# An attention and two-MLP kernel: the first pair's cluster assignment split by head, filler matmuls at the start, the first tokens' squares summed on GpSimd, the last output steps ordered tile by tile

**Trace summary.** How to read it: one execution, slowest core, us unless ns; L and a number is a source line. 1 busy time by engine, 2 the same in 40 slices (tenths; PEclk the granted TensorE clock), 3 DMA queues, 4 the chain that set the end, 5 groups by cost and what they waited for, 6 DMA issues and landing times.

```text
span 810.4 us, 11628 instructions
## 1 busy us (share of the span) xinstructions
PE 783.7 (97%) x3769; PEld 604.8 (75%) x3769; DVE 510.0 (63%) x881; ACT 341.3 (42%) x590; POOL 204.2 (25%) x151
## 2 busy tenths in 40 slices
PE   2799999999999999999999999999999999999997
PEld 1566666676657888788888888878888888878885
DVE  1667777757866555576776545476775554566664
ACT  4366776667663323243334322243334222233331
POOL 5299999987871000000000200000000000000000
PEclk9999999999999999999999999999999999999999
DMA  4244344441424222222234232222224323122321
GB/s 154 78 108 124 83 123 121 115 109 42 115 67 159 85 103 78 77 79 105 85 122 158 99 106 86 70 78 104 92 103 148 138 78 116 52 79 103 104 90 52
DMA packets 38006, 80.82 MB, mean 100 GB/s; under 512 B 6232, under 2 KB 10328, under 8 KB 37968
## 3 DMA queue, kind: packets, MB, share of 16 engines
q1 hardware_dynamic: 37776, 80.26, 31.1%
q10 hardware_dynamic: 192, 0.10, 0.1%
HBM read 62.98 MB, written 3.15 MB: 82 GB/s over the span
## 4 chain that ended last, share of the span: by engine, by line
PE 94%; ACT 1%; DVE 1%; DMA 1%; SPq 1%; issue 1%; ACTq 0%; POOL 0%; DVEq 0%; POOLq 0%
PE psum L993 8%; PE psum L999 8%; PE psum L994 8%; PE psum L847 8%; PE psum L837 6%; PE psum L1011 5%; PE psum L1012 5%; PE psum L1026 5%; PE psum L1027 5%; PE psum L1017 5%; PE psum L1031 5%; PE psum L822 4%; PE psum L972 4%; PE psum L973 4%; PE psum L977 4%; PE psum L825 4%
## 5 line engine op out<-in xcount | busy, mean ns | idle before, releaser
L602 DVE TENSOR_REDUCE m_half<-psum 128x1 f32<-128x384 f32 x192 | 104.4, 557 | 60.9 <-PE psum L837 60.5
L415 ACT ACTIVATE p_all<-psum 128x384 f32<-128x384 f32 x192 | 87.6, 487 | 63.6 <-PE psum L825 61.6
L993 PE MATMUL psum<-x_hi,q 128*128 128x512 f32 x288 | 112.3, 390 | 0.0
L344 POOL TENSOR_TENSOR acc<-acc,p_all 128x768 f32<-128x768 f32 x60 | 110.0, 1833 | 8.3 <-ACT p_all L415 4.2
L994 PE MATMUL psum<-x_hi,k 128*128 128x512 f32 x288 | 112.1, 389 | 0.0
L741 DVE TENSOR_TENSOR acc<-p_all,psum 128x512 f32<-128x512 f32 x36 | 24.7, 687 | 126.2 <-ACT p_all L525 126.2
L475 ACT ACTIVATE q<-raw 128x512 fp32r<-128x512 f32 x84 | 53.2, 633 | 109.2 <-PE psum L1031 68.6
L837 PE MATMUL psum<-k,q 80*128 80x384 f32 x192 | 76.7, 407 | 13.7 <-DMA k<-rows_t 9.5
L525 ACT ACTIVATE p_all<-psum 128x512 f32<-128x512 f32 x36 | 21.6, 599 | 159.6 <-PE psum L999 159.6
L675 DVE TENSOR_TENSOR k<-raw,q 128x512 fp32r<-128x512 f32 (+1 forms) x84 | 76.7, 914 | 0.6 <-ACT q L469 0.6
L999 PE MATMUL psum<-x_lo,q 128*128 128x512 f32 x288 | 77.0, 389 | 0.0
(11 more groups left out here) (122 smaller groups left out, 1451.8 us busy)
## 6 DMA issues: line engine op xcount, KB each, us to landing
raw<-w_dram SPq DMA_DIRECT2D x132, 256.0 KB, 2.9
raw<-w_dram SPq DMA_DIRECT2D x36, 512.0 KB, 3.6
raw<-qk_dram SPq DMA_DIRECT2D x8, 768.0 KB, 4.4
vv<-v_dram SPq DMA_DIRECT2D x8, 384.0 KB, 3.4
k<-k SPq DMA_DIRECT2D x8, 384.0 KB, 3.5
q<-lo SPq DMA_DIRECT2D x8, 384.0 KB
x_t<-x_h SPq DMA_DIRECT2D x32, 96.0 KB, 2.2
out_dram<-p_all SPq DMA_DIRECT2D x12, 256.0 KB, 2.4
```

The costliest lines, as they stand in the source:

```text
L344: g.tensor_tensor(acc[h % 2][:], first[:], p_of(h, i)[:], ALU.add).then_inc(added, 1)
L415: s.activation(p_of(h, kt)[:, HALF * e:HALF * e + HALF], psum[:, n % NS, 0:HALF], ACT.Exp, scale=SCALE).then_inc(exped, 1)
L602: d.tensor_reduce(m_half[:, w // 2, w % 2:w % 2 + 1], ps_max[w % NM], AX.X, ALU.max).then_inc(max_taken, 1)
L993: t.matmul(bank, wi_hi[par][:, q], x_hi[:, c, :], start=(c == 0), stop=False)
```

**Timings so far.**

| what | before |
|---|---|
| median of 3 runs | 814.41 us (813.13 to 815.0) |
| the profiled execution | 812.39 us, its span 810.4 us |
| granted TensorE clock, mean | 0.998 |
| busy: PE, VectorE, ScalarE, GpSimd | 97%, 63%, 42%, 25% |
| one row-maximum reduction (VectorE) | 557 ns mean |
| one sum of 768 columns (GpSimd) | 1833 ns mean |

**Reference program.**

```python
q_assign = np.argmax(np.einsum('bhsd,hcd->bhsc', q_n, c_n), axis=-1)
k_assign = np.argmax(np.einsum('bhsd,hcd->bhsc', k_n, c_n), axis=-1)
mask = q_assign[:, :, :, None] == k_assign[:, :, None, :]
scores = np.where(mask, scale * np.matmul(q, k.transpose(0, 1, 3, 2)), -1000000000.0)
attn = np.exp(scores - np.max(scores, axis=-1, keepdims=True))
attn = attn / (np.sum(attn, axis=-1, keepdims=True) + 1e-09)
x = np.matmul(attn, v)                     # then (B, H, S, D) -> (B*S, H*D)
# first MLP, 512 -> 1536 -> 512
xn = x / np.sqrt(np.mean(x * x, axis=-1, keepdims=True) + 1e-06) * rms_g
g = xn @ w_gate
x = (g * (1.0 / (1.0 + np.exp(-g))) * (xn @ w_val)) @ w_out
# second MLP, 512 -> 2048 -> 512
r = np.maximum(x @ w_in, 0.0)
out = (s * (r * r) + b) @ w_out
```

**Patch.**

- The first pair is assigned head by head: head 0 and head 1 have matmul groups, VectorE steps and rows of their own (`first_clusters`, `first_turned` to `first_rows`); VectorE does what GpSimd did, and the rows and keys of head 0 are placed ahead of those of head 1. The second pair's `cluster_max` moves ahead of the maxima of head 0.
- TensorE runs matmuls whose result is not used (`keep_running`): 5 of 512 columns after the first cluster matmuls, 17 after the second pair's, and 768 columns ahead of each maximum matmul of head 0 but the first.
- GpSimd sums the four squares of the first tokens in head 13, so that TensorE multiplies one sum by ones (4 matmuls) rather than four parts (16 matmuls). This, the root and the normalisation move from heads 10 to 13 to head 14, rounding from head 14 to 15.
- In the last step of each MLP the low-half matmuls are interleaved with the high-half ones, so that each output tile ends by itself; the copies start tile by tile, and ScalarE issues the last store.

The diff, cut to its core:

```diff
+            def place_first_pair():
+                sp.wait_ge(rounded, 1)
+                sp.dma_start(k1[0][0:D, 0].bitcast(F32), k2[0][D:P, 0].bitcast(F32)).then_inc(placed_first[0], DMA)
+                for i in range(2):
+                    sp.wait_ge(first_dve, F_ROWS[i])
+                    for g in range(NG):
+                        sp.dma_start(q1[0][D:D + NCL, i, TG * g:TG * g + TG].bitcast(F32),
+                                     rows_t[32 * g:32 * g + NCL, i]).then_inc(placed_first[i], DMA)
+
...
-                pool.wait_ge(rounded, N_RND * G + (4 if i else 1))
+                pool.wait_ge(rounded, N_RND * G + (4 if i else 1 if G else 2))
+                if G == 0:
+
+                    pool.wait_ge(first_dve, F_BELOW_FIRST[1])
                 if i == 0 and G > 0:
...
             def add_squares(gr, c):
                 pool.wait_ge(sq_act, DT * gr + c + 1)
...
                 else:
-                    pool.wait_ge(sq_pool, 3 * (gr - 1) + c - 1)
+                    pool.wait_ge(sq_pool, 3 * gr + c - 1)
                 g.tensor_tensor(sq[:], xn[:, 0, :] if c == 1 else sq[:], xn[:, c, :],
                                 ALU.add).then_inc(sq_pool, 1)
...
+                if h == 13:
+                    add_squares(0, 1)
                 if live(h):
                     add(h, 3)
-                if h % 2 == 1 and pairs:
+                if h == 13:
+                    add_squares(0, 2)
+                if h % 2 == 1 and pairs and G > 0:
                     below_first(G)
                 if live(h):
                     add(h, 4)
+                if h == 13:
+                    add_squares(0, 3)
+                if live(h):
                     add(h, 5)
...
             s.activation(cen_n[:, 1:2], cen_n[:, 0:1], ACT.Sqrt).then_inc(cen_act, 1)
+            s.activation(warm[:], cen_n[:, 0:1], ACT.Exp)
             act.wait_ge(const_dve, 1)
...
-            s.activation(warm[:], cen_n[:, 0:1], ACT.Exp)
...
-                p, what, i = G % 2, (0, 1, 1, 0, 2, 2)[n], (0, 0, 1, 1, 0, 1)[n]
+
+                p, what, i = G % 2, ((0, 1, 1, 0, 2, 2) if G else (1, 0, 2, 0, 1, 2))[n], (
+                    (0, 0, 1, 1, 0, 1) if G else (0, 0, 0, 1, 1, 1))[n]
...
+            def place_key_rows(i):
+                act.wait_ge(first_dve, F_ROWS[i])
+                for g in range(NG):
+                    act.dma_start(k1[0][D:D + NCL, i, TG * g:TG * g + TG].bitcast(F32),
+                                  rows_t[32 * g + NCL:32 * g + 2 * NCL, i]).then_inc(placed_first[i], DMA)
+
+            round_heads(0, 0)
+            round_heads(0, 1)
+            first_sign(0)
+            round_heads(0, 2)
+            first_hot(0)
+            first_sign(1)
+            place_key_rows(0)
+            round_heads(0, 3)
+            first_hot(1)
+            round_heads(0, 4)
+            act.wait_ge(rounded, 5)
+            act.dma_start(k1[0][0:D, 1].bitcast(F32), k2[0][D:P, 1].bitcast(F32)).then_inc(placed_first[1], DMA)
+            round_heads(0, 5)
+            place_key_rows(1)
...
-                    if h == 11 and kt == 2:
+                    if h == 14 and kt == 3:
                         root(0)
-                    if h == 14 and kt < 2:
+                    if h == 15 and kt < 2:
                         round_x(0, 2 * kt)
                         round_x(0, 2 * kt + 1)
...
+                wait(act, stored, g * 4 * DMA)
+                act.wait_ge(o_done, 3 * g + 2)
+                s.activation(o_sb[1], psum[:, 5, :], ACT.Copy).then_inc(o_act, 1)
                 act.wait_ge(outs_done, g * ST + ST)
-                for r in (0, 2):
-                    wait(act, stored, g * 4 * DMA)
-                    s.activation(o_sb[r], psum[:, 4 + r, :], ACT.Copy).then_inc(o_act, 1)
+                s.activation(o_sb[3], psum[:, 7, :], ACT.Copy).then_inc(o_act, 1)
+                act.wait_ge(o_act, 2 * g + 2)
+                act.dma_start(out[g * 4 + 3], o_sb[3]).then_inc(stored, DMA)
...
             d.memset(den_t[:, :, 32:33], EPS_SUM).then_inc(const_dve, 1)
+
+            dve.wait_ge(const, 3)
+            d.tensor_copy(x_hi[:, 0, :], ones[:, 0:1].broadcast_to([P, G_TOK])).then_inc(still_set, 1)
...
+                d.tensor_reduce(col_of_head(cl_max, i), of_head(cl_t, i), AX.X, ALU.max).then_inc(first_dve, 1)
+
+            def first_below(i):
+                dve.wait_ge(first_dve, F_BELOW[i] - 1)
+                d.tensor_tensor(of_head(cl_d, i), of_head(cl_t, i),
+                                col_of_head(cl_max, i).unsqueeze(2).broadcast_to(head_wide),
+                                ALU.subtract).then_inc(first_dve, 1)
+
+            def first_ranked(i):
+                dve.wait_ge(first_act, F_SIGN[i])
+                d.tensor_tensor(of_head(cl_w, i), of_head(cl_s, i), ramp[:].unsqueeze(1).broadcast_to(head_wide),
+                                ALU.add).then_inc(first_dve, 1)
+                dve.wait_ge(first_dve, F_BELOW_FIRST[i] - 2)
+                d.tensor_reduce(col_of_head(cl_wmax, i), of_head(cl_w, i), AX.X, ALU.max).then_inc(first_dve, 1)
+                dve.wait_ge(first_dve, F_BELOW_FIRST[i] - 1)
+                d.tensor_tensor(of_head(cl_d, i), of_head(cl_w, i),
+                                col_of_head(cl_wmax, i).unsqueeze(2).broadcast_to(head_wide),
+                                ALU.subtract).then_inc(first_dve, 1)
+
+            def first_rows(i):
+                dve.wait_ge(first_act, F_HOT[i])
+                d.transpose(rows_t[:, i], hot[:, i].rearrange("p j c -> p (j c)")).then_inc(first_dve, 1)
+
+            dve.wait_ge(const, N_CONST)
+            first_turned(0)
+            first_best(0)
+            first_below(0)
+            first_turned(1)
+            first_ranked(0)
+            first_best(1)
+            first_below(1)
+            first_rows(0)
+            first_ranked(1)
+            cluster_max(1)
+            first_rows(1)
+
             for h in range(FIRST, BH):
                 GO = (h + 3) // 2
-                odd = h % 2 == 1 and 0 <= GO < NPAIR
+                odd = h % 2 == 1 and 1 <= GO < NPAIR
                 GR = (h + 2) // 2
-                rows = h % 2 == 0 and 0 <= GR < NPAIR
+                rows = h % 2 == 0 and 1 <= GR < NPAIR
                 if h == BH - 1:
                     add_last(1)
                     add_last(2)
...
                         mean_squares(0, psum[:, 7, G_TOK - 4:G_TOK])
-                    if h == 12 and w == 5:
-                        reciprocal_rms(0)
-                    if h == 13 and w in (4, 9):
-                        if w == 4:
-                            dve.wait_ge(rr_wide, 1)
-                            dve.wait_ge(par_in, 3 * DMA)
-                        for c in range(2):
-                            normalise(0, c if w == 4 else 2 + c, psum[:, 7, :])
                 if live(h + 1):
                     join_max(h + 1)
                 if odd:
                     first_max(GO)
+                if h == 14:
+                    reciprocal_rms(0)
                 if live(h - 1):
                     finish(h - 1)
+                if h == 14:
+                    dve.wait_ge(rr_wide, 1)
+                    dve.wait_ge(par_in, 3 * DMA)
+                    for c in range(DT):
+                        normalise(0, c, psum[:, 7, :])
...
                 pair2(F2 // 2 - 1, last=True)
-                dve.wait_ge(outs_done, g * ST + ST)
-                for r in (1, 3):
-                    wait(dve, stored, g * 4 * DMA)
+                wait(dve, stored, g * 4 * DMA)
+                for r in (0, 2):
+                    dve.wait_ge(o_done, 3 * g + r + 1)
                     d.tensor_copy(o_sb[r], psum[:, 4 + r, :]).then_inc(o_dve, 1)
...
+            def keep_running(cols):
+
+                t.matmul(psum[:, 1, 0:cols], ident_r[:], x_hi[:, 0, 0:cols], start=True, stop=True)
+
...
 
-                    pe.wait_ge(placed1[p], (G // 2 + 1) * N_P1)
-                    pe.wait_ge(rounded, N_RND * G + 5 + i)
+                    if G == 0:
+                        pe.wait_ge(placed_first[i], N_P1)
+                        pe.wait_ge(rounded, 6 if i else 3)
+                    else:
+                        pe.wait_ge(placed1[p], placed1_by(G))
+                        pe.wait_ge(rounded, N_RND * G + 5 + i)
                     wait(pe, m_copied, h)
                 wait(pe, max_taken, U * h + w + 1 - NM)
+                if h == 0 and w > 0:
+                    keep_running(G_TOK)
...
 
                 wait(pe, rden_set, 4 * h - 3)
-                pe.wait_ge(cl_dve, 4 * min((h + 4) // 2, NPAIR - 1) + 1)
-                if h == 10:
-                    pe.wait_ge(ms_set, 1)
-                if h == 12:
+                pe.wait_ge(cl_dve, 4 * min((h + 2) // 2, NPAIR - 2) + 1)
+                if h == 14:
...
 
+            def first_clusters():
+                pe.wait_ge(r_in[0], DMA)
+                for i in range(2):
+                    for g in range(NG):
```

(153 more changed lines are left out.)

48 lines of the change are left out of this document (22 added, 26 removed).

**Effect.** Faster: a run takes 1.6% less time than it did.

The changed kernel takes 801.25 us (median of 4 runs, 801.0 to 801.39) against 814.70 us of the kernel before in the same job (813.13 to 815.52): a ratio of 0.9837, 95% interval 0.982 to 0.9854. The profiled execution took 801.0 us, its span is 799.2 us.

The account below looks back on a forecast made before the run. The prediction took TensorE, busy 97% of the span, to set the end from the first score on; 8 + 4.4 - 1 + 2 = 13.4 us gained gave 801.0 us, range 797.0 to 806.0.

Parts of the forecast that it names:

- the opening: First pair assigned head by head, without GpSimd: first score near 24.5 to 25.5 us, 8 us gained.
- the give-back: Sum, root and normalisation in head 14 and GpSimd's sums delaying head 13's denominators: 1 us lost.
- the tail: Stores at the kernel's end: with three of four gone ahead, the end comes 2 us sooner.
- the squares: One-column matmuls cut to a quarter (2.7 us) and slow matmuls behind them staying fast (1.7 us): 4.4 us gained.
- The rival: Slower case: fillers hold TensorE past head 0's rows, head 14's root and normalisation stall it; 816 us, slower 0.03.

**Why the prediction came true, and which of its terms did not.**

The kernel went from 814.70 to 801.25 us by three parts. Taken back alone, the opening by head costs 6.8 us (808.05), the new way to sum the first squares 6.6 us (807.86), the order of the last output steps 3.2 us (804.44). These add up to 16.6 rather than 13.4 us. The largest share of the excess lies with the old sums: in the profiled executions the stretch from head 11's to head 12's maxima takes 13.17 us without them and 18.57 in the kernel before, but 21.74 with them put back into the changed kernel; what makes it longer there stays open.

The forecast of 801.0 us had the parts and their order right. That it came within 0.3 us is luck: of its 13.4 us the two traces show 11.2. The opening gave 2.2 us less than forecast, the give-back took 0.8 more, the tail gave 0.55 less, 1.3 came from seams in the MLPs that were not counted, and the other 2 us lie between the profiled execution that its terms were read from and the median that it started from, as told under the squares.

**The opening, forecast at 8 us** (head 0's rows at 10.6 us, its first maximum near 15, the 12 maxima in 6.7, turning and copying them in 2.5). The mechanism holds: the first pair's steps at half width and without GpSimd bring the rows at 11.07 instead of 14.68 us, and later heads are merely shifted. The size does not: the first score moves from 33.07 to 27.61 us, 5.5 us, of which 3.6 are won at the rows already, and the lead stays between 5.0 and 5.8 up to head 11. The step that failed is that the 12 maxima go at VectorE's pace of 557 ns. They took 8.8 us, from the first maximum matmul at 15.58 to the end of the last reduction at 24.40 us, at 1.44 us a pair: each filler waits until a PSUM bank is free and only then runs ahead of the maximum, so VectorE idles 0.35 us a pair. (Without fillers it idles 0.32 us a pair, as a maximum then takes 0.69 us, and a pair takes 1.34 us.) Turning and copying the maxima took 3.2 us, forecast at 2.5. Nor did TensorE keep its full clock: it worked 1.78 of the 4 us from 24 on, and its granted clock was 0.53 from 28.5 to 35.6 us. With all fillers removed the kernel took 802.14 us, so by the medians they are worth 0.9 us, and the split by head with its new order makes the gain. That the opening costs 6.8 us when it is taken back alone, and not 5.8, goes with a longer slow stretch in that execution: head 1's maxima are turned at 44.05 us, in the kernel before at 42.60.

Which of half width, missing GpSimd steps and the new order gives most of it no run separates. For the 3.6 us at the rows the two traces allow an estimate. Three GpSimd steps of 0.84 to 1.00 us became VectorE steps of 0.36 (1.6 us), and the VectorE and ScalarE steps around them are 1.0 us shorter at half width. Another 0.5 us is ScalarE's order: in the kernel before it was still rounding queries when the input of the one-hot step was ready (13.13 us) and came to it at 13.65; now its rounding in between ends before that input comes.

**The squares, forecast at 4.4 us** (2.7 for a burst of one-column matmuls cut to a quarter, 1.7 for slow matmuls behind it). Right in the profiled executions: 5.4 us between head 11's and head 12's maxima, less 0.98 us for the smaller sums in head 14. The 4.6 us of slow matmuls that the forecast names would, at its 0.32 and 0.18 us a matmul, be worth 2.0 us and not 1.7; the granted clock of that trace shows about 3.5 us at half, which costs about 1.7. That the slow matmuls belong to the burst was read from the trace and is shown by adding work to the changed kernel: the 16 one-column matmuls, result unused, take it to 808.44 us, and granted clock 0.50 behind them; 32 matmuls of 128 columns at the same place take it to 805.82 us, at granted clock 1.00. As these also differ in number format and operands, that it is the width the clock goes by is not shown.

The forecast took the slow stretch as fixed. It is not: in timed runs of the kernel before the time mostly goes with the mean granted clock (813.3 us at 0.998, 814.65 at 0.995, 815.8 at 0.993, but also 812.32 at 0.996), and the profiled execution it was read from, 812.39 us, had a short one (0.998). By the spans the change brings 11.2 us; the medians differ by 13.45. The remaining 2 us are the distance from the profiled execution of before to its median, 814.70. The mean clocks suggest that the low clock makes part of it; some 1 us it does not account for, as other runs at 0.998 took 813.3 to 813.6 us. No trace of the kernel before at a low mean clock is on record.

**The give-back, forecast at 1 us** (sum, root and normalisation moved into head 14 keep TensorE waiting, and GpSimd's sums delay head 13's denominators). It is larger. From head 12's maxima to the first MLP matmul the kernel loses 2.76 us of its lead: 0.98 for the sums (counted above), waits of 0.43 us for the copied maxima of head 13, ahead of head 14's (the widening of the roots used to run there and covered it), of 0.30 ahead of the widened roots and of 0.78 ahead of the first MLP matmul, where VectorE still works on the weights; 0.3 us are spread over the rest. With the old sums put back TensorE has none of these three waits. The term that failed is the size, 1.8 us beside the sums, and the waits do not end on GpSimd but on VectorE and ScalarE, which now work on root, normalisation and rounding later than before.

**The tail, forecast at 2 us** (three of the four stores gone ahead). It brings 1.45 us: only two stores are issued before the last copy starts, and the last one is issued 0.63 us after that start rather than 2.0. Not counted were the seams inside the MLPs, where the next part's first operand is now ready earlier: about 0.2 us at each, 1.3 us in all up to the last matmul.

**The rival** (fillers hold TensorE past the rows, head 14 stalls it for its whole chain, 816 us) did not come: the first maximum started behind the last of the 17 fillers at 15.58 us, against 15.51 without fillers, and the chain moved into head 14 left three waits of under 0.8 us each.

**What to carry to other kernels.**

A burst of narrow matmuls is priced with what comes behind it: look at the granted clock and at the duration of the same matmul after the burst, and let another engine do the adding where it has room. Fillers that are put between a wait and the matmul it releases lengthen the very chain they are to help; here they ended at a gain of 0.9 us, no more than the same opening varied between executions. When one profiled execution is the source of a forecast, compare its own time with the median first: 2 us of this result lay in that difference.

**What the hardware showed unexpectedly.**

- TensorE can be busy without a break in the profile and yet be granted half its clock: 4.00 of 4.00 us busy at 0.50 behind one-column matmuls, at 1.00 behind 128-column ones. The Trainium skill's page "TensorE: Matmul & The Clock Gate" (section "Wait — 56ns, not 53.3ns?") gives a matmul of N columns N divided by 1.2 GHz at the lower level and by 2.4 GHz plus some 2.5 ns at the full one; for 384 columns that is, as an estimate from these figures, 320 and 162 ns. The traces agree for the lower level (0.32 us) and show 0.18 us at the full one.
- The slow stretch that comes with the same burst differs. By the granted clock in the rows, half clock lasted about 3.5 us in the profiled execution before, where it began behind the burst, about 7 us with the burst added to the changed kernel and about 10 us with the old sums put back there; in these two it began while the burst ran. What makes the difference stays open.
- The granted clock is 1.00 in the rows of the opening of the kernel before, while its maxima take 0.70 us and its first scores 0.32: in that opening the durations tell the clock, the column does not.
